# Sixteen heads of clustered attention ahead of two MoE stages: probabilities as the stationary operand of the value product

## What was changed

The operands of the value product change places. For each key tile and each of the six token tiles, the 128x128 piece of the probabilities is loaded and the 65 value columns move; the result has tokens on partitions, and the six results of a head stand side by side in one PSUM bank, with the product of ones and `vsum` behind them in the same bank. There are two such banks, used in turn. The copy of `ps_o` by ScalarE, the six transposes, `o_sb` and the use of the ring for them are gone; VectorE reads the bank directly and frees it.

```diff
--- before.py
+++ after.py
@@ -45,8 +45,6 @@
             order.append(("V", h, 0))
         if far:
             order += [("Q2", h + 2, 0), ("K2", h + 2, 0)]
-        if 0 <= h - 1 < heads:
-            order.append(("OUT", h - 1, 0))
         if ahead:
             order += [("Q1", h + 1, 0), ("K1", h + 1, 0)]
             order += [("MAX", h + 1, j) for j in range(tiles)]
@@ -103,7 +101,7 @@
         at = ExitStack()
         ps_s = psum(at, "ps_s", [P, 2, 512])
         ps_r = [psum(at, f"ps_r{i}", [P, 2, 512]) for i in range(2)]
-        ps_o = psum(at, "ps_o", [P, 2, 512])
+        ps_o = [psum(at, f"ps_o{i}", [P, 512]) for i in range(2)]
 
         def ab(name, shape, dt=F32):
             return at.enter_context(nc.sbuf_tensor(name, shape, dt))
@@ -117,7 +115,6 @@
         raw = [ab(f"raw{i}", [P, 3, T * D]) for i in range(2)]
         nat_q = [ab(f"nat_q{i}", [P, T, QW], F32R) for i in range(2)]
         nat_k = [ab(f"nat_k{i}", [P, T, KW], F32R) for i in range(2)]
-        o_sb = ab("o_sb", [D + 1, S])
         nat_v = ab("nat_v", [P, T, C], F32R)
         v1 = [ab(f"v1_{i}", [P, T, D + 2]) for i in range(2)]
         vsum = [ab(f"vsum{i}", [P, D]) for i in range(3)]
@@ -243,7 +240,7 @@
         exp_done = sem("exp_done")
         pv_done = sem("pv_done")
         vsum_done = sem("vsum_done")
-        o_saved = sem("o_saved")
+        o_free = sem("o_free")
         stored = sem("stored")
         zeroed = sem("zeroed")
         wg_loaded = sem("wg_loaded")
@@ -527,13 +524,6 @@
                 nc.scalar.copy(dst[0:rows, :].rearrange("p (a c) -> p a c", a=2),
                                src[0:rows, :, 0:HALF]).then_inc(free, 1)
 
-            def save_o(h):
-                act.wait_ge(pv_done, (h + 1) * T)
-                if h >= 1:
-                    filled(act, "OUT", h - 1, 0)
-                nc.scalar.copy(o_sb[:].rearrange("p (a c) -> p a c", a=2),
-                               ps_o[0:D + 1, :, 0:HALF]).then_inc(o_saved, 1)
-
             def exps(h, js):
                 for j in js:
                     act.wait_ge(s_done, h * T + j + 1)
@@ -546,8 +536,6 @@
                 here, ahead, far = 0 <= h < NH, 0 <= h + 1 < NH, 0 <= h + 2 < NH
                 if here:
                     save("V", h, q1[h % 2], C)
-                if 0 <= h - 1 < NH:
-                    save_o(h - 1)
                 if far:
                     save("Q2", h + 2, q2[(h + 2) % 3], 2 * D)
                 if here:
@@ -716,16 +704,18 @@
             def out_rows(h):
                 em = empty[h % 2]
                 nc.vector.tensor_scalar(den[:], em[:], float(S), 1e-9, ALU.mult, ALU.add).then_inc(norm_chain, 1)
-                ps, free = filled(dve, "OUT", h, 0)
-                ot = ps[:, 0, 0:T * (D + 2)].rearrange("p (t d) -> p t d", t=T)
-                nc.vector.tensor_tensor(fix[:], last(em[:], D), mid(ps[:, 1, 0:D], T), ALU.mult).then_inc(norm_chain, 1)
+                dve.wait_ge(pv_done, (h + 1) * T)
+                ps = ps_o[h % 2]
+                ot = ps[:, 0:T * (D + 2)].rearrange("p (t d) -> p t d", t=T)
+                vs = ps[:, T * (D + 2):T * (D + 2) + D]
+                nc.vector.tensor_tensor(fix[:], last(em[:], D), mid(vs, T), ALU.mult).then_inc(norm_chain, 1)
                 dve.wait_ge(norm_chain, 4 * h + 1)
                 nc.vector.tensor_tensor(den2[:], den[:], ot[:, :, D], ALU.add).then_inc(norm_chain, 1)
                 dve.wait_ge(norm_chain, 4 * h + 3)
-                nc.vector.tensor_tensor(num[:], ot[:, :, 0:D], fix[:], ALU.add).then_inc(free, 1)
+                nc.vector.tensor_tensor(num[:], ot[:, :, 0:D], fix[:], ALU.add).then_inc(o_free, 1)
                 nc.vector.reciprocal(rden[:], den2[:]).then_inc(norm_chain, 1)
                 dve.wait_ge(norm_chain, 4 * h + 4)
-                drained(dve, "OUT", h, 0)
+                dve.wait_ge(o_free, h + 1)
                 b, hh = h // H, h % H
                 nc.vector.tensor_tensor(x[:, b * T:(b + 1) * T, hh * D:(hh + 1) * D], num[:],
                                         last(rden[:], D), ALU.mult).then_inc(x_ready, 1)
@@ -983,23 +973,18 @@
                 pe.wait_ge(exp_done, h * T + j + 1)
                 if j == 0:
                     pe.wait_ge(split_v, h + 1)
-                    if h >= 1:
-                        pe.wait_ge(o_saved, h)
-                for a in range(2):
-                    ins = nc.tensor.matmul(ps_o[0:D + 1, a, 0:HALF], v1[h % 2][:, j, 0:D + 1],
-                                           probs[j % 2][:, a * HALF:(a + 1) * HALF],
-                                           start=(j == 0), stop=(j == T - 1))
+                    if h >= 2:
+                        pe.wait_ge(o_free, h - 1)
+                o = ps_o[h % 2]
+                for t in range(T):
+                    ins = nc.tensor.matmul(o[:, t * (D + 2):t * (D + 2) + D + 1], probs[j % 2][:, t * P:(t + 1) * P],
+                                           v1[h % 2][:, j, 0:D + 1], start=(j == 0 and t == 0),
+                                           stop=(j == T - 1), skip_group_check=True)
+                if j == T - 1:
+                    pe.wait_ge(vsum_done, h + 1)
+                    ins = nc.tensor.matmul(o[:, T * (D + 2):T * (D + 2) + D], ones[:], vsum[h % 3][:],
+                                           start=False, stop=True, skip_group_check=True)
                 ins.then_inc(pv_done, 1)
-
-            def out_turn(h):
-                dst = use("OUT", h, 0)
-                pe.wait_ge(vsum_done, h + 1)
-                nc.tensor.matmul(dst[:, 1, 0:D], ones[:], vsum[h % 3][:], start=True, stop=True)
-                pe.wait_ge(o_saved, h + 1)
-                for t in range(T):
-                    ins = nc.tensor.transpose(dst[:, 0, t * (D + 2):t * (D + 2) + D + 1],
-                                              o_sb[:, t * P:(t + 1) * P], ident[0:D + 1, 0:D + 1])
-                ins.then_inc(ring_full, 1)
 
             def similarities(h):
                 dst = use("SIM", h, 0)
@@ -1041,8 +1026,6 @@
                     scores(h, 0)
                 if far:
                     turn_k2(h + 2)
-                if behind:
-                    out_turn(h - 1)
                 if here:
                     scores(h, 1)
                     products(h, 0)
```

## The computation

```python
# q, k, v: (2, 8, 768, 64) float32; centroids (8, 16, 64)
mask = q_assign[:, :, :, None] == k_assign[:, :, None, :]
scores = scale * np.matmul(q, k.transpose(0, 1, 3, 2))
scores = np.where(mask, scores, -1000000000.0)
scores = scores - np.max(scores, axis=-1, keepdims=True)
attn = np.exp(scores)
attn = attn / (np.sum(attn, axis=-1, keepdims=True) + 1e-09)
return np.matmul(attn, v).astype(np.float32)
...
x = np.ascontiguousarray(attn_out.transpose(0, 2, 1, 3)).reshape(B * S, H * D)
x = _moe_ref(x=x, **moe_kwargs)
return _moe2_ref(x=x, **moe2_kwargs)
```

## Baseline

| what | before |
|---|---|
| time, median of 3 runs | 950.41 us (947.83 to 951.0) |
| profiled execution: its own time | 952.85 us |
| profiled execution: span of the records | 951.1 us |
| mean granted TensorE clock | 0.937 |
| busy: TensorE matmul / weight load | 846.8 us (89%) / 694.9 us (73%) |
| busy: VectorE / ScalarE / GpSimd | 553.4 / 373.1 / 398.0 us |

### Its profile

How to read it: one execution, slowest core, us unless ns; L and a number is a source line. 1 busy time by engine, 2 the same in 40 slices (tenths; PEclk the granted TensorE clock), 3 DMA queues, 4 the chain that set the end, 5 groups by cost and what they waited for, 6 DMA issues and landing times. The chain is left out here.

```text
span 951.1 us, 12323 instructions
## 1 busy us (share of the span) xinstructions
PE 846.8 (89%) x4287; PEld 694.9 (73%) x4288; DVE 553.4 (58%) x1038; ACT 373.1 (39%) x544; POOL 398.0 (42%) x296
## 2 busy tenths in 40 slices
PE   4999999999998887199999999568879997997997
PEld 4677777777776587187888888457758886986895
DVE  2566566756667512044545454248976875785776
ACT  2344544554453310214333333035444453453553
POOL 5422242233225920838977777164521221221222
PEclk9999999999999965599999999869989998998999
DMA  2111211121140200836767667251000000000000
GB/s 74 63 37 48 81 39 49 46 75 48 37 136 23 67 1 2 300 120 223 250 212 219 205 205 220 78 156 45 1 1 34 1 1 34 1 1 33 1 1 34
DMA packets 35984, 76.08 MB, mean 80 GB/s; under 512 B 4320, under 2 KB 10464, under 8 KB 35936
## 3 DMA queue, kind: packets, MB, share of 16 engines
q10 hardware_dynamic: 14976, 37.75, 12.7%
q1 hardware_dynamic: 19040, 31.36, 10.1%
q0 software_dynamic: 1920, 6.34, 2.1%
HBM read 59.39 MB, written 16.06 MB: 79 GB/s over the span
## 5 line engine op out<-in xcount | busy, mean ns | idle before, releaser
L484 POOL TENSOR_TENSOR w_lo<-stage,w_hi 128x1024 fp32r<-128x1024 f32 x72 | 170.4, 2409 | 44.1 <-ACT w_hi L597 44.0
L509 POOL TENSOR_TENSOR g_lo<-t_g,g_hi 128x384 fp32r<-128x384 f32 x64 | 67.3, 1051 | 230.1 <-ACT g_hi L650 230.1
L989 PE MATMUL ps_o<-probs,v 128*65 128x384 f32 x384 | 143.0, 496 | 0.0
L597 ACT CAST w_hi<-stage 128x1024 fp32r<-128x1024 f32 x72 | 74.8, 1049 | 173.5 <-POOL w_lo L484 77.8
L741 DVE TENSOR_REDUCE row_max<-ps_r 128x1 f32<-128x768 f32 x96 | 87.5, 952 | 87.0 <-PE ps_r L1022 87.0
L542 ACT ACTIVATE probs<-ps_s 128x768 f32<-128x768 f32 x96 | 78.0, 812 | 97.8 <-PE ps_s L978 97.7
L1177 PE MATMUL ps_acc<-w_hi,g_hi 128*128 128x512 f32 x192 | 80.1, 417 | 18.3 <-ACT g_hi L650 14.1
L1166 PE MATMUL ps_in<-x_hi,w_hi 128*128 128x384 f32 x256 | 87.3, 341 | 1.4 <-DVE x_lo L853 1.4
L1166 PE MATMUL ps_in<-x_hi,w_lo 128*128 128x384 f32 x256 | 87.2, 341 | 0.0
L1166 PE MATMUL ps_in<-x_lo,w_hi 128*128 128x384 f32 x256 | 86.8, 339 | 0.0
L989 PEld LDWEIGHTS ps_o<-probs,v 128*65 128x65 f32 x384 | 52.2, 139 | 40.3 <-issue 36.8
(11 more groups left out here) (159 smaller groups left out, 1885.8 us busy)
## 6 DMA issues: line engine op xcount, KB each, us to landing
stage<-in_moe_w_dram ACTq DMA_DIRECT2D x56, 512.0 KB, 4.2
sorted_rows<-zeros SPq DMA_DIRECT2D x21, 258.0 KB, 3.9
x_in<-sorted_rows SPq DMA_DIRECT2D x18, 258.0 KB, 3.2
stage<-in_moe_w_dram SPq DMA_DIRECT2D x8, 512.0 KB, 5.3
sorted_rows<-y_sb SPq DMA_DIRECT2D x16, 256.0 KB, 4.5
stage<-in_moe_w_in_dram ACTq DMA_DIRECT2D x8, 512.0 KB, 5.0
stage<-in_moe_w_out_dram ACTq DMA_DIRECT2D x8, 512.0 KB, 3.7
raw<-in_q_dram SPq DMA_DIRECT2D x16, 192.0 KB, 2.4
```

What stands on the lines that cost most here:

```text
L484: nc.gpsimd.tensor_tensor(w_lo[par][:, c, :], stage[:, c % STAGES, :], w_hi[par][:, c, :].bitcast(F32), ALU.subtract).then_inc(w_ready, 1)
L509: nc.gpsimd.tensor_tensor(g_lo[f % 2][:], t_g[:], g_hi[f % 2][:].bitcast(F32), ALU.subtract).then_inc(g_ready, 1)
L597: nc.scalar.copy(w_hi[par][:, c, :], stage[:, c % STAGES, :]).then_inc(w_hi_done, 1)
L989: ins = nc.tensor.matmul(ps_o[0:D + 1, a, 0:HALF], v1[h % 2][:, j, 0:D + 1], probs[j % 2][:, a * HALF:(a + 1) * HALF], start=(j == 0), sto ...
```

## Expected

TensorE's own time was taken to bound the attention. Value passes (-1 to +4 us), the moved ones product (net +2 us) and the last head's tail (-1.3 us) summed to about +2 us: 952.5 us, range 946 to 963 us.

## Measured

Change in run time: +1.4%.

| what | before | after |
|---|---|---|
| time, median | 949.31 us, 4 executions (947.83 to 951.0) | 997.91 us, 4 executions |
| single executions | 947.83, 948.21, 950.41, 951.0 | 964.33, 964.35, 1031.48, 1151.17 |
| profiled execution: time / span | 952.85 / 951.1 us | 964.33 / 962.5 us |
| mean granted TensorE clock | 0.937 | 0.925 |
| busy: TensorE matmul / weight load | 846.8 / 694.9 us | 858.4 / 776.6 us |

The ratio of the times is 1.0139, 95% interval 1.0113 to 1.0165. It rests on the two executions at 964 us and leaves out the two longer ones, which have no trace; the traces of executions of 1017 to 1182 us in the experiments show half speed over long stretches of the attention. The trace of the change is of the execution of 964.33 us.

The account below looks back on a forecast made before the run.

Parts of the forecast that it names:

- halving the moving columns gains nothing: Value product in the attention: twelve load-bound passes take 1.29 to 1.34 us against 1.3 us, -1 to +4 us over 96 key tiles.
- taking out the copy and the six transposes wins only 0.1 us per head: Between heads: of 0.57 us filled by ones product and transposes, 0.1 us is won, as scores wait for the exponential.
- moving the product of ones adds about 0.22 us: At each head's sixth key tile, where nothing hides the ones product: net +0.12 us per head, +2 us in all.
- the sum: Whole kernel: value passes, moved ones product and shorter last tail together give +0 to +5 us, about +2 us.
- these parts add up to the end of the program: Whole program: the separate gains and losses in the attention give +0 to +5 us, about +2 us, in the kernel time.
- the tail behind the last head gets 1.3 us shorter: Behind the last head: the 0.80 us copy, the transposes and their waits go, -1.3 us.
- the clock stays as it was: TensorE in the attention: the forecast of 952.5 us counted on the granted clock of 1.00 seen before the change.
- A falling clock: Attention, some 280 us: short moves lower the mean clock to 0.9 from 1.00, costing about 30 us and giving 981 us.

## Review

### Why the change made the kernel slower, and where the prediction held

**The main cause: once TensorE's clock is down, the swapped products of 65 moving columns can run on at half speed for long stretches, where the old products, and swapped ones widened to 128 columns, had full speed back within 5 us of a product's start.** TensorE sets the pace of the attention, so its clock is the time. In the execution of 964 us the clock fell to 0.50 at a wait for VectorE just before the last head, in the kernel before as well as in the changed one. Before, it was back at 1.00 after 3.4 us and a key tile (the scores and the value product of 128 keys) took 2.00 us; after, it stayed at 0.50 to the end of the head and a key tile took 3.84 us, though from 326 us on TensorE was occupied without a gap. The last attention result came 10.7 us later (349.4 instead of 338.7 us), 10.0 us of it lost in the last head, and the end of the program 11.5 us later. With 128 moving columns in place of 65, with the same number and size of loads, the clock came up in the first and in the last head of the traced execution and seven executions took 953.57 to 957.44 us; beside them on the same chip six executions of the change took 968.48 to 1189.09 us. When twelve matmuls of 384 columns were put into the last head, the clock rose at their end and the swapped products after them ran at full speed in the traced execution. With only the last head swapped, behind an old product after which the clock was up, the kernel took 950.94 us, ratio 1.0003.

The same cause makes the times spread. At the start of the program the clock is down, and when it comes up differs from execution to execution: in two traces of the changed kernel full speed comes at 44 and at 217 us, in the one with the twelve added matmuls at 183 us, and with fifteen heads swapped one execution ran all fifteen at half speed, 418 ns a pass instead of 275 and 34.59 us a head instead of 18.90, and took 1182 us. The fall ahead of the last head differs too: in the changed kernel's execution of 1031.74 us the wait there was 1.38 us, against 1.40 us in that of 964 us, but the clock stayed up and a key tile took 2.05 us. The median of 997.91 us is a middle of such executions and no time of the kernel's work. An estimate of that time: at the last but one head the execution of 1031.74 us was 78.6 us behind that of 964 us, all of it from the start, and without this it would have taken about 953 us.

What TensorE did before the clock came up is the same each time. Apart from the one behind the twelve added matmuls, the traces record five rises within swapped heads of 65 columns (at 44.1, 182.8, 217.3, 254.9 and 405.1 us, in four executions), and each falls within the product of a head's second key tile, behind twelve turns of the next head's queries and keys (128 moving columns each) and four passes of scores. The last head has no such turns, as no head follows, and in the execution of 964 us it did not recover. The place is not enough by itself: the execution of 1182 us passed it in fifteen heads and stayed down.

This is told by the durations of the passes and by the recorded changes of the clock, which agree: in the execution of 1031.74 us the first record is a rise at 217.3 us, and the swapped passes last 417 ns up to 217.1 us and 275 ns from there on. Only the column misleads. It shows 1.00 ahead of the first record, also in a stretch of 50 us in which TensorE ends 221 matmuls instead of 409. The Trainium skill, page "TensorE: Matmul & The Clock Gate", section "Seeing it yourself", warns that clock records in traces have been observed to be unreliable on trn2; the traces here do not bear that out, as just said of the 217.3 us. The Trainium skill says on the same page, in "What's actually happening", that "the default state is throttled, and activity releases the throttle". Here TensorE was occupied for all of 450 us, from 50 to 500 us of the longest execution with a trace, and the clock stayed down, so in these runs being occupied was not enough; the measurement decides.

The steps of the prediction, one by one:

- **That halving the moving columns gains nothing, because each pass is bound by its 128x128 load: right.** Forecast were 1.29 to 1.34 us for the twelve passes, measured 12 x 0.107 = 1.28 us, against 1.3 us for the four passes before; a key tile in the steady part takes 2.72 us after and 2.73 us before. The Trainium skill, page "TensorE: Matmul & The Clock Gate", section "LDWEIGHTS (loading the stationary operand)", gives a load as its columns over 1.2 in ns, an estimate of 107 ns for 128 columns, and the traces agree at full clock with 0.107 us from pass to pass.
- **That taking out the copy and the six transposes wins only 0.1 us per head, because the next scores wait for an exponential: right.** The stretch from the first to the second scores of a head went from 1.93 to 1.82 us, with a new wait of 0.28 us at its end.
- **That moving the product of ones adds about 0.22 us, net +0.12 us per head: too small.** A head takes 18.90 us instead of 18.53 in the steady part, +0.38 in the mean of twelve heads. Between the turn of V and the next scores it is +0.33 (2.60 instead of 2.27 us); there the ones product takes 0.20 us and the swapped product in front of it 1.34 us to the next start, where the old one took 0.99. The terms that the sum has were mis-sized by 0.26 us a head.
- **That these parts add up to the end of the program, +0 to +5 us: wrong.** They did add up, to 5.7 us at the first scores of the last head but one (302.30 instead of 296.57 us). But within that head the kernel before lost what the changed one did not: it waited 2.87 us for its ring of PSUM tiles, until VectorE had read the output there, and ran at half speed for 3.4 us behind that. The changed kernel no longer uses the ring for the output. After a last wait for VectorE in both, the last head began only 0.7 us late.
- **That the tail behind the last head gets 1.3 us shorter: nearly right, 1.0 us.** From the start of the last product of ones to the last attention result it was 3.0 us before and 2.0 us after.
- **That the clock stays as it was: wrong, and this step decided.** The forecast of 952.5 us, with 946 to 963 us around it, took the clock of the kernel before for granted. A falling clock was named as the strongest way to something slower, with 30 us as its price and a mean of 0.9. The kind of loss was the right one, the way to it was not: the swapped products held full speed from 44 to 320 us, but did not bring it back in the last head. And it is not an even loss but all or nothing in long stretches: 10 us where it catches the last head only, some 230 us where it catches all heads but the last (1182.23 against 950.27 us). The time by the ratio of 1.0139, 962.5 us, lies just inside the range, and that is luck: 10 us of it are the clock in the last head, for which the sum had no term, while without it the sum would have been close (about 953 us by the estimate above). The two executions at 964 us lie just above the range, the longer ones far above.

What stays open: why the clock rises at the second key tile in one head or execution and not in another, why it falls ahead of the last head in one execution of the changed kernel and not in another, and why it falls in mid-attention when the last product of a head is moved behind the turn of the keys (1121 to 1171 us in four executions).

### What to carry to other kernels

When a change makes the moving operand narrow under a full-width load, cost it twice: by pass time, where loads may hide all of it, and at half clock, where each stretch that begins after a wait may stay. Look in the trace of before for places where the clock is down (the start, and behind each long wait) and ask after what work there it comes up; that work should not be what the change thins out. Time more than a few executions, and check the column of the clock against the durations of a known pass, above all ahead of the first recorded change.

### What the runs showed of the hardware that was not expected

- TensorE occupied without a gap does not by itself get the full clock: passes of 128x128 weights with 65 float32 columns ran at 418 ns from 38 us to 548 us, without idle time from 50 to 500; with an old product (384 columns a pass) behind them it came up 3.0 us after that product's start. At full speed the same passes take 275 ns.
- The same swapped work can run on at full speed: 60 to 300 us in the trace of the change, no pass over 276 ns. It is no rule: with the last product of each head moved behind the turn of the keys the clock fell again at 285.6 us.
- All five rises recorded in swapped heads with no matmuls added fall at the same place of a head, behind twelve turns of 128 columns and the scores that follow them.
- More work was faster: nearly twice the moving columns took the median from 1031.77 us to 955.47 us on the same chip.
- The clock column of the profile reads 1.00 ahead of the first recorded change, although the passes there ran at half speed (up to 217.3 us in one trace, up to 555.5 us in another); the recorded changes themselves fall where the durations change.
